# Moving an attention block's weight transposes from TensorE to VectorE and DRAM, inside a fused attention and mixture-of-experts kernel

## The diff under test

In the body, the weights of a step are written by ScalarE's exponential in the layout that `weights_of` gives, and VectorE transposes them in 32 x 32 blocks into `blocks`. SyncE stores `blocks` to a scratch buffer in DRAM, waits for the store, and reads it back in four transfers, one for each group of 32 partitions of `pT`; a step's tile is 128 x 384 floats, or 192 KB, and the reads fetch it in runs of 32 floats (128 bytes). TensorE's transposes and the PSUM copies of the body go. A step's reads stand behind its own store in SyncE's queue, and the keys' and values' loads and the weight load of the next unit stand behind these moves. The w2 load moves from SyncE's queue to ScalarE's. The lead keeps TensorE's transposes.

```diff
--- before.py
+++ after.py
@@ -14,7 +14,7 @@
 P = 128
 
 
-def build(nc, qk_t, v_n, probs, w1, w2, phi, m2w1, m2w2, out):
+def build(nc, qk_t, v_n, probs, w1, w2, phi, m2w1, m2w2, scratch, out):
 
 
 
@@ -158,6 +158,7 @@
 
             neg_s = [sb(f"neg_s{i}", [P, 2, BAND]) for i in range(2)]
             pT = [sb(f"pT{i}", [P, 3, P]) for i in range(2)]
+            blocks = [sb(f"blocks{i}", [P, 3 * P]) for i in range(2)]
             pr = [sb(f"pr{i}", [P, 2, BAND]) for i in range(PR[0])]
 
             qk_sb = [sb("qk_a", [P, 2, S]), qk_odd, sb("qk_b", [P, 2, S]), qk_odd_b]
@@ -241,7 +242,8 @@
         s_rinv = sem("s_rinv")
         s_norm = sem("s_norm")
         s_tp = sem("s_tp")
-        s_ta = sem("s_ta")
+        s_pT = [sem(f"s_pT{i}") for i in range(2)]
+        s_scr = [sem(f"s_scr{i}") for i in range(2)]
         s_td = sem("s_td")
         s_pv = sem("s_pv")
         s_oc = sem("s_oc")
@@ -323,7 +325,6 @@
         FIRST = -5
         FILL = {0: 4, 1: 4, 2: 4, 3: 4, 4: 4, 5: 4}
 
-        DVE_MORE = (LEAD + 1) // 2
 
 
 
@@ -395,12 +396,21 @@
                 return banks[:, LEAD_SCORES[a % 2]:LEAD_SCORES[a % 2] + 2, 0:BAND]
             return banks[:, 3:5, BAND * (a % 2):BAND * (a % 2) + BAND]
 
-        def transposed(a, lead):
-
-            if lead:
-                both = bank[2 + a % 2].rearrange("p (h q) -> p h q", h=4)
-                return both[:, 0:3:2, :], both[:, 1, :]
-            return banks[:, 3:5, 2 * BAND:2 * BAND + WIN], bank[5][:, 2 * WIN:3 * WIN]
+        def transposed(a):
+
+            both = bank[2 + a % 2].rearrange("p (h q) -> p h q", h=4)
+            return both[:, 0:3:2, :], both[:, 1, :]
+
+        def weights_of(p, n, a, lead):
+
+            buf = pr_of(n, a, lead).rearrange("p h k -> p (h k)")
+            if is_first(p, a):
+                return buf.rearrange("p (b k) -> p b k", b=3)[:, 0:3:2, :]
+            return buf.rearrange("p (h k) -> p h k", h=2)
+
+        def moved(n, a):
+
+            return ATT // 2 * n + a // 2 - LEAD // 2
 
         def pair_tokens(p, n, a):
 
@@ -434,7 +444,10 @@
         EXP_AT = [1, 2, 18, 19, 36, 37]
         INV_AT = [2, 3, 19, 20, 37, 38]
         NORM_AT = [3, 5, 20, 22, 38, 40]
-        TRANS_AT = [8, 12, 25, 29, 43, 47]
+        TRANS_AT = [5, 7, 22, 24, 40, 42]
+        OUT_BLOCKS_AT = [6, 8, 23, 25, 41, 43]
+        IN_BLOCKS_AT = [7, 8, 24, 25, 42, 43]
+        SECOND_AT = (9, 26)
         BODY_END = NQ * len(PIECES)
         ATTEND_AT = [17, 17, 35, 35, BODY_END, BODY_END]
         OUT_AT = [18, 18, 36, 36, BODY_END, BODY_END]
@@ -539,6 +552,8 @@
 
         @block.sync
         def _(sp):
+            for s_x in s_pT + s_scr:
+                sp.sem_inc(s_x, FROM)
             def qk_load(p, n, w):
 
                 b = buf_of(p, n, w)
@@ -558,7 +573,6 @@
 
             def w2_load(p, e, u):
 
-                sp.wait_ge(s_mm2, FROM + NTP * unit(p, e, u) - NTP)
                 sp.dma_start(w2_raw[u % 2][:, :, :],
                              w2[e][u].rearrange("p (k n) -> p k n", k=FT)
                              ).then_inc(s_w2[u % 2], 16)
@@ -598,22 +612,45 @@
                     w2_load(0, 0, 0)
             sp.dma_start(prob[:, :, :], probs.rearrange("p (t e) -> p t e", t=NT)).then_inc(s_pin, 16)
 
-            def attention_loads(p, n, second):
-
-                if second:
-                    sp.wait_ge(s_pv, FROM + place(n, 0))
-                    v_load(p, n, 1)
-                    return
+            def attention_loads(p, n):
+
                 sp.wait_ge(s_sc, FROM + freed_a(p, n))
                 qk_load(p, n, 0)
                 sp.wait_ge(s_pv, FROM + freed_a(p, n))
                 v_load(p, n, 0)
+
+            def second_keys(p, n):
+
                 sp.wait_ge(s_sc, FROM + place(n, 0))
                 qk_load(p, n, 1)
 
+            def second_values(p, n):
+
+                sp.wait_ge(s_pv, FROM + place(n, 0))
+                v_load(p, n, 1)
+
+            def blocks_out(p, n, a):
+
+                sp.wait_ge(s_tp, FROM + place(n, a) + 1)
+                sp.nop(nofuse=True)
+                sp.wait_ge(s_pT[a % 2], FROM + 64 * moved(n, a))
+                sp.nop(nofuse=True)
+                sp.dma_start(scratch[a % 2], blocks[a % 2][:, :]).then_inc(s_scr[a % 2], 16)
+
+            def blocks_in(p, n, a):
+
+                sp.wait_ge(s_scr[a % 2], FROM + 16 * moved(n, a) + 16)
+                sp.nop(nofuse=True)
+                sp.wait_ge(s_pv, FROM + place(n, a) - 1)
+                sp.nop(nofuse=True)
+                moves = scratch[a % 2].rearrange("(c k) (b g q) -> g k b c q", c=4, b=3, g=4)
+                for g in range(4):
+                    sp.dma_start(pT[a % 2][32 * g:32 * g + 32, :, :].rearrange("k b (c q) -> k b c q", c=4),
+                                 moves[g]).then_inc(s_pT[a % 2], 16)
+
             def region_free():
 
-                sp.wait_ge(s_td, PASSES * KD * (ATT // 2) + DVE_MORE)
+                sp.wait_ge(s_td, LEAD)
                 sp.wait_ge(s_pv, FROM + PASSES * STEPS)
                 sp.wait_ge(s_norm, FROM + PASSES * STEPS)
                 sp.wait_ge(s_oc, FROM + PASSES * STEPS)
@@ -630,14 +667,23 @@
             def expert(p, e, last):
                 ap = p + 2 if last else p + 1
                 for u in range(NQ):
-                    for load, d in ((w1_load, 2), (w2_load, 1)):
-                        nxt = later(p, e, u, last, d)
-                        if nxt is not None:
-                            load(*nxt)
+                    ahead = later(p, e, u, last, 2)
+                    if ahead is not None:
+                        w1_load(*ahead)
                     if p + 1 == PASSES and not last:
                         early_quarter(e, u)
-                    if ap < PASSES and u % 2 == 0:
-                        attention_loads(ap, KD * (p + 1) + e + 1, u // 2)
+                    if ap < PASSES and u == 0:
+                        attention_loads(ap, KD * (p + 1) + e + 1)
+                    for k in range(len(PIECES)):
+                        t = len(PIECES) * u + k
+                        for s_ in body_steps(p, e, last, OUT_BLOCKS_AT, t):
+                            blocks_out(*s_)
+                        for s_ in body_steps(p, e, last, IN_BLOCKS_AT, t):
+                            blocks_in(*s_)
+                        if ap < PASSES and t == SECOND_AT[0]:
+                            second_keys(ap, KD * (p + 1) + e + 1)
+                        if ap < PASSES and t == SECOND_AT[1]:
+                            second_values(ap, KD * (p + 1) + e + 1)
 
             for p in range(PASSES):
                 with sp.Fori(0, E - 1) as e:
@@ -712,9 +758,9 @@
 
             def norm(p, n, a, lead):
                 w = width(p, a)
-                buf = pr_of(n, a, lead)
                 pool.wait_ge(s_rinv, place(n, a) + 1)
-                pool.tensor_tensor(buf[:, :, 0:w], buf[:, :, 0:w],
+                buf = weights_of(p, n, a, lead)
+                pool.tensor_tensor(buf, buf,
                                    rinv[:, a, :].unsqueeze(2).broadcast_to([P, 2, w]),
                                    ALU.mult).then_inc(s_norm, 1)
 
@@ -855,16 +901,16 @@
 
         @block.scalar
         def _(act):
-            for s_x in (s_exp, s_oc, s_rplus, s_ta):
+            for s_x in (s_exp, s_oc, s_rplus):
                 act.sem_inc(s_x, FROM)
             act.sem_inc(s_u1, 1)
             def exps(p, n, a, lead):
                 w = width(p, a)
-                buf = pr_of(n, a, lead)
+                buf = weights_of(p, n, a, lead)
                 act.wait_ge(s_neg, FROM + place(n, a) + 1)
                 act.wait_ge(s_tp, FROM + place(n, a) - PR[not lead] + 1)
                 for h in range(2):
-                    ins = act.activation(buf[:, h, 0:w], neg_s[a % 2][:, h, 0:w], ACT.Exp,
+                    ins = act.activation(buf[:, h, :], neg_s[a % 2][:, h, 0:w], ACT.Exp,
                                          bias=negmax[:, a, h:h + 1], scale=-1.0,
                                          accum_out=rsum[:, a, h:h + 1])
                 ins.then_inc(s_exp, 1)
@@ -873,15 +919,6 @@
                 act.wait_ge(s_exp, FROM + place(n, a) + 1)
                 sums = rsum[:, a + 1 - two_steps(n, a, lead):a + 1, :]
                 act.activation(sums, sums, ACT.Copy, bias=1e-9).then_inc(s_rplus, two_steps(n, a, lead))
-
-            def pT_copy(p, n, a, lead):
-                act.wait_ge(s_tp, FROM + place(n, a) + 1)
-                act.wait_ge(s_pv, FROM + place(n, a) - 1)
-                front, rest = transposed(a, lead)
-                ins = act.activation(pT[a % 2][:, 0:3:2, :], front, ACT.Copy)
-                if not is_first(p, a):
-                    ins = act.activation(pT[a % 2][:, 1, :], rest, ACT.Copy)
-                ins.then_inc(s_ta, 1)
 
             def out_copy(p, n, a):
                 act.wait_ge(s_pv, FROM + place(n, a) + 1)
@@ -960,6 +997,12 @@
```

(74 more changed lines are left out.)

## The computation

```python
def _attn_ref(q, k, v):
    scores = scale * np.matmul(q, k.transpose(0, 1, 3, 2))
    scores = np.where(mask, scores + bias[None], -1000000000.0)   # 0 <= rel < 128
    attn = np.exp(scores - np.max(scores, axis=-1, keepdims=True))
    attn = attn / (np.sum(attn, axis=-1, keepdims=True) + 1e-09)
    return np.matmul(attn, v).astype(np.float32)

def _moe_ref(x, domain_probs, w1, w2):          # x: 2304 x 512, E = 4, F = 1024
    p = domain_probs / (domain_probs.sum(-1, keepdims=True) + 1e-09)
    for e in range(E):
        h = np.maximum(x @ w1[e], 0.0)
        out += p[:, e:e + 1] * (h @ w2[e])

def _moe2_ref(x, phi, w1, w2):                  # 8 experts, 4 slots each
    logits = x @ phi
    ...
    slot_out[e] = np.maximum(slot_input[e] @ w1[e], 0.0) @ w2[e]
    ...
    return (softmax(logits, axis=1) @ slot_out)
```

## Where the time went without the edit

| | |
|---|---|
| time, median of 3 (lowest, highest) | 949.41 us (949.2, 949.98) |
| the profiled execution: time, span | 950.01 us, 948.2 us |
| TensorE matmul busy | 927.7 us, 98% |
| TensorE weight loads busy | 782.2 us, 82% |
| GpSimd busy | 630.6 us, 67% |
| VectorE busy | 565.5 us, 60% |
| ScalarE busy | 450.9 us, 48% |
| DMA queue of the loads, share of 16 engines | 34.4%, 117.03 MB |
| chain that ended last, TensorE's share | 87% |
| mean granted clock | 0.997 |

### Profiler output for the unedited kernel

How to read it: one execution, slowest core, us unless ns; L and a number is a source line. 1 busy time by engine, 2 the same in 40 slices (tenths; PEclk the granted TensorE clock), 3 DMA queues, 4 the chain that set the end, 5 groups by cost and what they waited for, 6 DMA issues and landing times.

```text
span 948.2 us, 18256 instructions
## 1 busy us (share of the span) xinstructions
PE 927.7 (98%) x5997; PEld 782.2 (82%) x5997; DVE 565.5 (60%) x1111; ACT 450.9 (48%) x1018; POOL 630.6 (67%) x566
## 2 busy tenths in 40 slices
PE   8999999999999999999999999999999999999994
PEld 5588888888888888888888888888888989897532
DVE  5876656655656775655655655865656565655702
ACT  5855455445545664544544544654444444433312
POOL 5988676676679796676676679886666667651000
PEclk9999999999999999999999999999999999999998
DMA  7722241241231331331231311213241314147896
GB/s 297 272 85 81 83 147 48 91 141 45 95 138 46 102 133 45 95 139 44 99 133 44 103 56 46 88 67 134 67 133 66 133 66 135 47 153 275 347 394 249
DMA packets 32659, 117.69 MB, mean 124 GB/s; under 512 B 3040, under 2 KB 3168, under 8 KB 32608
## 3 DMA queue, kind: packets, MB, share of 16 engines
q1 hardware_dynamic: 32608, 117.03, 34.4%
HBM read 112.30 MB, written 4.72 MB: 123 GB/s over the span
## 4 chain that ended last, share of the span: by engine, by line
PE 87%; POOL 3%; DMA 2%; DVE 2%; ACT 1%; issue 1%; SPq 0%; DVEq 0%; ACTq 0%; POOLq 0%
PE banks L1557 41%; PE banks L1538 35%; DMA slot_w<-m2w 2%; PE banks L1398 2%; PE banks L1448 1%; PE banks L1461 1%; PE banks L1428 1%; PE banks L1690 1%; PE banks L1502 1%; PE banks L1616 1%; PE banks L1425 1%; POOL h_lo L768 0%; PE banks L1671 0%; POOL pr L717 0%; POOL xT_lo L784 0%
## 5 line engine op out<-in xcount | busy, mean ns | idle before, releaser
L1207 DVE SCALAR_TENSOR_TENSOR acc<-banks,prob,acc 128x512 f32<-128x512 f32 x288 | 215.5, 748 | 201.9 <-PE banks L1557 201.4
L1557 PE MATMUL banks<-w_hi,h_hi 128*128 128x512 f32 x576 | 228.6, 397 | 0.3 <-POOL h_lo L768 0.3
L1557 PE MATMUL banks<-w_hi,h_lo 128*128 128x512 f32 x576 | 228.4, 397 | 0.0
L1557 PE MATMUL banks<-w_lo,h_hi 128*128 128x512 f32 x576 | 227.2, 394 | 0.0
L768 POOL TENSOR_TENSOR h_lo<-c,h_hi 128x384 fp32r<-128x384 f32 x141 | 152.5, 1097 | 106.2 <-ACT c L960 105.9
L748 POOL TENSOR_TENSOR ws_lo<-w_sum,ws_hi 128x1024 fp32r<-128x1024 f32 x47 | 113.5, 2415 | 66.4 <-ACT ws_hi L934 66.4
L958 ACT ACTIVATE h_hi<-c 128x384 fp32r<-128x384 f32 x141 | 73.3, 520 | 152.2 <-PE banks L1557 81.8
L1557 PEld LDWEIGHTS banks<-w_hi,h_lo 128*128 128x128 f32 x576 | 107.9, 187 | 23.4
L1538 PE MATMUL banks<-xT_lo,ws_hi 128*128 128x384 f32 x376 | 126.4, 336 | 0.0
L1538 PE MATMUL banks<-xT_hi,ws_lo 128*128 128x384 f32 x376 | 125.9, 335 | 0.0
L1538 PE MATMUL banks<-xT_hi,ws_hi 128*128 128x384 f32 x376 | 125.8, 335 | 0.0
(11 more groups left out here) (196 smaller groups left out, 1537.4 us busy)
## 6 DMA issues: line engine op xcount, KB each, us to landing
w_raw<-w SPq DMA_DIRECT2D x96, 512.0 KB, 3.7
slot_w<-m2w SPq DMA_DIRECT2D x4, 2048.0 KB, 11.8
early<-m2w SPq DMA_DIRECT2D x12, 512.0 KB, 5.4
early<-m2w SPq DMA_DIRECT2D x3, 2048.0 KB, 12.0
qk_a<-qk_t SPq DMA_DIRECT2D x10, 576.0 KB, 6.2
v_a<-v_n SPq DMA_DIRECT2D x10, 576.0 KB, 7.1
qk_b<-qk_t SPq DMA_DIRECT2D x10, 576.0 KB, 7.7
v_b<-v_n SPq DMA_DIRECT2D x10, 576.0 KB, 5.2
```

Source lines behind the costliest of these rows:

```text
L1207: dve.scalar_tensor_tensor(acc[:, tile, :], ps_y[tt % 2][:, :], prob[:, tile, bass.ds(e, 1)], acc[:, tile, :], ALU.mult, ALU.add).then_inc ...
L1557: ins = pe.matmul(ps_y[tt % 2][:, :], hh[:, f, tt * P:(tt + 1) * P], wp[u % 2][:, f, :], start=m == 0, stop=m == 3 * FT - 1)
```

## On the chip

Run time went up by 3.4%.

The changed kernel takes 981.69 us (median of 4, 978.18 to 986.96) against 949.38 us, a ratio of 1.0344 with a 95% interval of 1.0312 to 1.0376: slower by 32 us. The profiled execution took 981.98 us, its span is 980.2 us.

The account below looks back on a forecast made before the run. The prediction took TensorE, busy for 98% of the span, to bound the kernel. From 949.38 us, 14 us won by removing transposes against 35 us lost to late w1 loads gave 970 us, range 932 to 1015.

Parts of the forecast that it names:

- the order on SyncE: SyncE's queue at the boundary: the w1 load now stands behind the second step's store and reads; the main cost added.
- The gain, 14 us at most: TensorE's queue in the body: dropping three transposes saves about 0.32 us a step, over 44 steps.
- The w1 load goes out 6.8 to 9.8 us late and lands 7 to 13 us late: SyncE's queue: w1 load issued near 317 to 320 instead of 310.18, landing at 321 to 327 instead of 313.9.
- four issues: SyncE's queue ahead of the w1 load: issuing four reads at 0.33 us each adds 1.3 us.
- 5 us lost in each of seven experts, by w1 through ScalarE's split of h: ScalarE's idle time hides 4 to 5 us of w1's lateness; 2 to 8 remain, 5 taken, 35 in all.
- The strongest way to the other side: SyncE's short reads drain in under 2 us a step, slack absorbs the late load: 936 us; chance of faster 0.32.

## Afterwards

### Why the prediction was right, and where its account was short

The measured 981.7 us lies within the forecast range (932 to 1015), on the side that was held likelier, 12 us above the 970 us that were named. The gain and the order on SyncE were seen rightly. That the loss came so near (44 us against 35) is in part luck, since most of TensorE's waits were not on the path that the prediction priced.

**The cause.** Reading the weights back from DRAM in runs of 128 bytes costs 40 of the 44 us that the moves lose: with the same four reads a step in runs of 1536 bytes, and SyncE's order unchanged, the kernel took 941.7 us. (That kernel leaves the blocks out of their places; it prices the runs and can't replace the change.) An issue of such a 48 KB read held SyncE for 0.62 us instead of 0.42 (medians), which at one boundary is 1.3 us for two steps' reads (5.14 less 3.85), and the read landed in 2.5 us instead of 1.8. The Trainium skill, "DMA: Bandwidth & Descriptors", section Specifications, puts the least transfer for full line rate at 512 bytes. The traces agree in direction, with 1.8 us at 1536 bytes and 2.5 us at 128.

How much SyncE's longer issue and how much the later landing is worth was not separated. A third thing goes with them: at one boundary the second step's reads waited 4.5 us for their store, at the like place with long runs 2.0 us. At five of seven boundaries of the changed kernel the w2 load, which the change put into ScalarE's queue, goes out at most 0.1 us behind that store or ahead of it, and the store lands in 4.4 to 4.8 us; at the two others, with the same short reads, it lands in 2.1 us. With long runs the w2 load goes out 0.4 to 0.7 us behind the store at all seven, and the store lands in 1.9 us. So the store's long wait goes with the w2 load beside it; no run put the w2 load back into SyncE's queue, and what that is worth stays open.

**The gain, 14 us at most.** Right: with the store and the reads left out altogether the kernel took 937.3 us, 12.6 us less than before. So VectorE's transposes, 0.57 us each, do fit into its idle time, and without the moves the w2 load in ScalarE's queue costs nothing that shows.

**The w1 load goes out 6.8 to 9.8 us late and lands 7 to 13 us late.** Right in kind and nearly in size: aligned by TensorE's first product of the unit, at one boundary it went out 10.4 us late (9.00 us behind that product instead of 1.39 us ahead of it), and GpSimd and ScalarE waited 9.01 and 9.68 us for it. One term of that sum was half of what it should have been: four issues take 2.6 us, not 1.3.

**5 us lost in each of seven experts, by w1 through ScalarE's split of h.** This is the step that was short: the moves cost 44 us, not 35, and the path was not the main one. The trace puts 8.7 of TensorE's 32.9 us of waits on low halves made from w1 or from h; the longest of them is 2.5 us, and the last three of the seven experts have none. Some lateness of w1 costs TensorE nothing: with long runs GpSimd and ScalarE still wait 5.14 and 5.81 us for it at the like boundary, and TensorE waits for no transfer. The prediction looked at one late transfer, where there are three kinds, and they fall close together in TensorE's queue, on the attention of a pair of steps and the scores that follow. The moved weights themselves come too late there (10.3 us of waits), so do the values and keys that stand behind them (8.6 and 3.3 us), and w1's lateness hides in part behind these (how much is not shown). That is why no single repair works: with keys and values issued ahead of the moves, and w1 ahead of the second step's, the kernel took 966.7 us, and the waits for the moved weights rose to 20.6 us; with TensorE not waiting for the moved weights it took 976.8 us, and the waits for the loads grew; with both it took 941.4 us. The prediction gave the moved weights no deadline at all; TensorE's next use of them is one.

**The clock was not in the sum.** TensorE's gaps in the body are 32.9 us, against 1.7 in the kernel without moves: 31.2 of the 44.5 us by which its span is longer. The mean granted clock fell from 0.997 to 0.986, which over 980.2 us is 10.8 us at full clock; the two make 42.0 us. In one place TensorE starts nothing for 2.5 us, and in the 3.5 us that follow the granted clock is 0.53, mostly the lower of its two levels; by that, the wait cost about 1.6 us more than its own length (3.5 times 0.47).

**The strongest way to the other side, reads that drain in under 2 us a step and 936 us,** was the right alternative. With long runs a step's four reads take 3.1 us from the first issue to the last landing (median; 4.6 with short runs), and that was short enough: the kernel took 941.7 us.

### What to carry to other kernels

Price a move through DRAM by the length of its contiguous runs before its bytes: here the same bytes in the same number of transfers cost 44 us or 4, by their runs alone. When a queue gets new work that waits, list everything behind it and also the new work's own reader, with the time at which each is needed; lateness that falls on the same wait hides, so repairs made one at a time look weak (15 and 5 us) where together they give 40. Look also at what other queues send at that moment: a store beside a large load took twice as long. On an engine that was never idle, count with a wait also what the granted clock shows in the stretch after it.

### What the runs showed of the hardware

A block transpose of 128 x 384 floats on VectorE took 0.57 us. The Trainium skill, "VectorE: DVE Perf Modes", section The three transpose paths, says that VectorE transposes 32 x 32 blocks only, not a full 128 x 128 tile. The kernel's reads, which put each block in its place, agree with that. A 192 KB store to DRAM landed in 2.1 us (median), in 4.4 to 4.8 us where a 512 KB load from ScalarE's queue went out beside it, and in 8.1 us where a step's short reads and two weight loads were in flight, at the worst boundary of the kernel that has keys, values and w1 issued earlier. The two 512 KB weight loads issued 0.6 us ahead of that store landed in 8.2 and 8.3 us, against medians of 3.9 and 3.4 us in that kernel.
